# Moving w_out's pieces, the opening chain reads and the last pair's sums in a fused attention and two-MLP kernel

### What is the reference?

```python
def _attn_ref(q, k, v):            # factor = 4, scale = 1/sqrt(D)
    q_d, k_d, v_d = means of q, k, v over groups of 4 positions
    out_d = softmax(scale * q_d @ k_d.T) @ v_d
    out_up = np.repeat(out_d, factor, axis=2)
    mask = np.abs(pos[:, None] - pos[None, :]) < factor
    scores = np.where(mask, scale * q @ k.T, -1000000.0)
    return out_up + softmax(scores) @ v

def _moe_ref(x, w1, w2, w3, w_out):      # d_ff = 768
    h = np.maximum(np.maximum(x @ w1, x @ w2), x @ w3)
    return h @ w_out

def _moe2_ref(x, w_in, w_out):           # d_ff = 2048
    h = x @ w_in
    return np.maximum(0.01 * h, h) @ w_out
```

### Which lines change?

It does four things.

- The sixteen pieces no longer start at position 34 with 2.8 positions between them, but stand at listed positions from 45.3 to 77.6.
- One unit's group sums on VectorE (item "D") stand 0.15 later, behind the items of another unit.
- The four reads of the chains that open chunks 1 and 2 go from VectorE to ScalarE (`open_chain`), with a semaphore of their own.
- For the last quad, VectorE makes the sums that GpSimd made; four of its seven products get another order of high and low parts; the last output is summed in two halves, and the last stores are issued from SyncE and ScalarE, two of them with half the rows.

```diff
-PIECE_AT, PIECE_EVERY = 34, 2.8
+PIECE_AT = (45.3, 47.1, 49.6, 51.4, 53.9, 55.9, 58.4, 60.3, 62.2, 64.8, 66.9, 69.3, 71.3, 73.4, 75.4, 77.6)
@@ first_phase
-            put(s_at - {4: 4.0, 7: 1.95, 9: 2.1}.get(u, 1.5), ("D", u + 2))
+            put(s_at - {4: 4.0, 7: 1.95, 9: 1.95}.get(u, 1.5), ("D", u + 2))
...
-        at = PIECE_AT + PIECE_EVERY * n
-        put(at - 2.0, ("LP", n))
-        put(at, ("PP", n))
-        put(at + 1.2, ("PH", n))
-        put(at + 2.2, ("PL", n))
-        put(at + 2.3, ("PS", n))
+        low = PIECE_AT[n]
+        put(PIECE_AT[n - 2] + 1.5 if n > 1 else low - 4.0, ("LP", n))
+        put(low - 1.5, ("PP", n))
+        put(low - 0.6, ("PH", n))
+        put(low, ("PL", n))
+        put(low + 0.1, ("PS", n))
@@
-G_ORDER = (0, 5, 1, 4, 3, 2, 6)
+G_ORDER, G_ENDING = (0, 5, 1, 4, 3, 2, 6), (0, 5, 4, 2, 3, 1, 6)
+def g_order(quad):
+    return G_ENDING if quad == NQT - 1 else G_ORDER
+def reads_by_scalar(quad):
+    return quad and quad % NQ == 0
@@ SyncE
+        def store_output(queue, a, j, m=None):
+            rows = out[a * KT * P:(a + 1) * KT * P, (NCH - 1) * CH + j * HALF:(NCH - 1) * CH + (j + 1) * HALF]
+            src = chain_sum[:, 1] if (a, j) == (1, 0) else o_stage[:, 2 * a + j]
+            if m is None:
+                rows = rows.rearrange("(m p) t -> p m t", p=P)
+            else:
+                rows, src = rows[m * P:(m + 1) * P], src[:, m]
+            queue.dma_start(rows, src).then_inc(last_stored, 16)
...
-            store_outputs(NCH - 1)
-            sp.wait_ge(out_stored, 16 * 4 * NCH)
+            sp.wait_ge(final, FINALS * (NCH - 1) + 3)
+            store_output(nc.sync, 0, 0)
+            sp.wait_ge(final, FINALS * (NCH - 1) + 4)
+            store_output(nc.sync, 1, 0)
+            sp.wait_ge(final, FINALS * (NCH - 1) + 6)
+            store_output(nc.sync, 0, 1, 1)
@@ GpSimd
-                token_sums(quad)
+                if quad + 1 < NQT:
+                    token_sums(quad)
...
-            pool.wait_ge(chain_read, reads_to(NQT - 1, 0))
+            pool.wait_ge(*reads_done(NQT - 1, 1))
             nc.gpsimd.tensor_tensor(chain_sum[:, 3], chain_sum[:, 3], chain_sum[:, 2], ALU.subtract).then_inc(last_apart, 1)
@@ ScalarE
+            def open_chain(quad, i):
+                c = quad // NQ
+                step = READS[quad][i]
+                n = second_order(quad)[step]
+                act.wait_ge(l2_done, NP * quad + step + 1)
+                act.wait_ge(final, FINALS * c if i else FINALS * (c - 1) + 6)
+                nc.scalar.activation(chain_sum[:, sum_after(quad, n)], chain_bank(chain_of(n)), ACT.Copy).then_inc(chain_opened, 1)
...
+                if c and q == 2:
+                    open_chain(quad - 2, 3)
...
                 copy(quad, 1)
+                if second:
+                    open_chain(quad - 1, 0)
                 copy(quad, 2)
+                if second:
+                    open_chain(quad - 1, 1)
...
                 g_high(quad, 5)
+                if second:
+                    open_chain(quad - 1, 2)
                 leaky(quad, 2)
+                if quad == NQT - 1:
+                    g_high(quad, 4)
+                    g_high(quad, 2)
                 leaky(quad, 3)
-            for n in G_ORDER[2:]:
+            for n in (3, 1, 6):
                 g_high(NQT - 1, n)
+            act.wait_ge(fourth_out, NCH)
+            store_output(nc.scalar, 1, 1)
+            act.wait_ge(final, FINALS * (NCH - 1) + 5)
+            store_output(nc.scalar, 0, 1, 0)
@@ VectorE
-                if quad:
+                if quad and not second:
                     read_chain(quad - 1, 0)        # and so for reads 1, 2 and 3
...
             last = NQT - 1
+            y00, y11, y01, y10 = g_raw[last % 2]
+            dve.wait_ge(g_raw_ready, 4 * last + 3)
+            dve.wait_ge(g_split, NP * last)
+            nc.vector.tensor_tensor(t_raw[:, 0], y11, y01, ALU.subtract).then_inc(t_sums_last, 1)
+            dve.wait_ge(t_sums_last, 1)
+            nc.vector.tensor_tensor(t_raw[:, 2], t_raw[:, 0], y00, ALU.add).then_inc(t_sums_last, 1)
+            nc.vector.tensor_tensor(t_raw[:, 1], y01, y00, ALU.subtract).then_inc(t_sums_last, 1)
+            g_low(last, 4)
+            g_low(last, 2)
+            dve.wait_ge(g_raw_ready, 4 * last + 4)
+            nc.vector.tensor_tensor(t_raw[:, 3], y10, t_raw[:, 2], ALU.subtract).then_inc(t_sums_last, 1)
+            g_low(last, 3)
             g_low(last, 1)
-            g_low(last, 4)
-            g_low(last, 3)
-            g_low(last, 2)
             read_chain(last, 0)
...
-            nc.vector.tensor_tensor(o_stage[:, 1], chain_bank(2), o_stage[:, 1], ALU.add).then_inc(final, 1)
+            for m in range(2):
+                nc.vector.tensor_tensor(o_stage[:, 1, m], chain_bank(2, m), o_stage[:, 1, m], ALU.add).then_inc(final, 1)
```

More of the change, by code:

```diff
@@ L432 @@
 READS = [[step for step, n in enumerate(second_order(quad)) if not ends_chain(quad, n)] for quad in range(NQT)]
+def reads_by_scalar(quad):
+    return quad and quad % NQ == 0
 def reads_to(quad, i):
-    return 4 * quad - quad // NQ + i
+    chunk, q = divmod(quad, NQ)
+    if reads_by_scalar(quad):
+        return 4 * (chunk - 1) + i
+    return 4 * (quad - max(0, chunk - (q == 0))) - chunk + i
 def read_before(quad, step):
@@ L577, in build @@
         out_stored = sem("out_stored")
+        last_stored = sem("last_stored")
         zeroed = sem("zeroed")
@@ L593, in build @@
         t_sums = sem("t_sums")
+        t_sums_last = sem("t_sums_last")
         x2_split_pool = sem("x2_split_pool")
@@ L650, in build @@
         chain_read = sem("chain_read")
+        chain_opened = sem("chain_opened")
         final = sem("final")
@@ L806, in chain_bank, with reads_done @@
             return (att_ps[:, 0:2], att_ps[:, 2:4], mlp_all[:, 0:2])[i][:, m, 0:HALF]
+        def store_output(queue, a, j, m=None):
[6 more added lines that the diff above has]
+            queue.dma_start(rows, src).then_inc(last_stored, 16)
+        def reads_done(quad, i):
+            return chain_opened if reads_by_scalar(quad) else chain_read, reads_to(quad, i)
         def apart_bank(m=slice(0, 2)):
@@ L834, in g_made @@
                 return g_raw_ready, 4 * quad + {0: 1, 5: 2, 1: 4}[n]
+            if quad == NQT - 1:
+                return t_sums_last, {4: 1, 2: 2, 3: 3, 6: 4}[n]
             return t_sums, 4 * quad + {4: 1, 3: 2, 2: 3, 6: 4}[n]
@@ L1011, in store_outputs @@
             def store_outputs(c):
-                ends = c == NCH - 1
-                for a, j, count in ((0, 0, 3), (1, 1, 0), (1, 0, 4), (0, 1, 5)) if ends else ((0, 0, 5), (0, 1, 6), (1, 1, 0), (1, 0, 7)):
+                for a, j, count in ((0, 0, 5), (0, 1, 6), (1, 1, 0), (1, 0, 7)):
                     if count:
@@ L1019, in store_outputs @@
                     rows = out[a * KT * P:(a + 1) * KT * P, c * CH + j * HALF:c * CH + (j + 1) * HALF]
-                    src = chain_sum[:, 1] if ends and (a, j) == (1, 0) else o_stage[:, 2 * a + j]
-                    sp.dma_start(rows.rearrange("(m p) t -> p m t", p=P), src).then_inc(out_stored, 16)
+                    sp.dma_start(rows.rearrange("(m p) t -> p m t", p=P), o_stage[:, 2 * a + j]).then_inc(out_stored, 16)
             for quad in range(NQT):
@@ L1041, in _ @@
                     load_tokens(c + 1)
-            store_outputs(NCH - 1)
-            sp.wait_ge(out_stored, 16 * 4 * NCH)
+            sp.wait_ge(final, FINALS * (NCH - 1) + 3)
[4 more added lines that the diff above has]
+            store_output(nc.sync, 0, 1, 1)
+            sp.wait_ge(out_stored, 16 * 4 * (NCH - 1))
+            sp.wait_ge(last_stored, 16 * 5)
         @block.gpsimd
@@ L1172, in first_difference @@
             def first_difference(c):
-                pool.wait_ge(chain_read, reads_to(NQ * (c + 1) - 1, 2))
+                pool.wait_ge(*reads_done(NQ * (c + 1) - 1, 2))
                 nc.gpsimd.tensor_tensor(chain_sum[:, 0], chain_sum[:, 1], chain_sum[:, 0], ALU.subtract).then_inc(sums_apart, 1)
@@ L1217, in _ @@
             nc.gpsimd.tensor_tensor(chain_sum[:, 1], o_stage[:, 2], chain_sum[:, 3], ALU.subtract).then_inc(last_apart, 1)
-            pool.wait_ge(chain_read, reads_to(NQT - 1, 3))
+            pool.wait_ge(*reads_done(NQT - 1, 3))
             nc.gpsimd.tensor_tensor(o_stage[:, 3], o_stage[:, 2], chain_sum[:, 2], ALU.subtract).then_inc(fourth_out, 1)
@@ L1557, in outputs @@
                     pe.wait_ge(w2_loaded[quad % 2], 16 * (quad // 2 + 1))
-                pe.wait_ge(g_split, NP * quad + G_ORDER.index(n) + 1)
+                pe.wait_ge(g_split, NP * quad + g_order(quad).index(n) + 1)
                 opens, apart = begins_chain(quad, n), quad == NQT - 1 and n == 6
@@ L1564, in outputs @@
                 elif quad == NQT - 1 and n == 5:
-                    pe.wait_ge(chain_read, reads_to(quad, 3))
+                    pe.wait_ge(*reads_done(quad, 3))
                 elif not opens:
@@ L1570, in outputs @@
```

(17 more changed lines are left out.)

### What did one profiled run look like?

How to read it: one execution, slowest core, us unless ns; L and a number is a source line. 1 busy time by engine, 2 the same in 40 slices (tenths; PEclk the granted TensorE clock), 3 DMA queues, 4 the chain that set the end, 5 groups by cost and what they waited for, 6 DMA issues and landing times. The chain is left out here.

```text
span 747.9 us, 14948 instructions
## 1 busy us (share of the span) xinstructions
PE 725.4 (97%) x5724; PEld 689.0 (92%) x5724; DVE 576.8 (77%) x860; ACT 379.1 (51%) x868; POOL 315.5 (42%) x349
## 2 busy tenths in 40 slices
PE   8999999999999999999999999999999999999995
PEld 7898989878888889999999999998999998999995
DVE  6877788779676573666949999999777799767766
ACT  4675655645454423433555665654544564455341
POOL 3887133234433453341236466455322445242225
PEclk9999999999999999999999999999999999999999
DMA  8552536586765433212576967698876676867732
GB/s 282 192 201 89 166 94 198 178 269 193 210 206 170 127 106 110 85 58 85 170 292 235 400 236 296 254 383 297 341 265 249 226 279 247 319 222 279 276 110 84
DMA packets 81909, 158.50 MB, mean 212 GB/s; under 512 B 7824, under 2 KB 68240, under 8 KB 75696
## 3 DMA queue, kind: packets, MB, share of 16 engines
q1 hardware_dynamic: 81840, 157.57, 60.5%
HBM read 118.75 MB, written 38.80 MB: 211 GB/s over the span
## 5 line engine op out<-in xcount | busy, mean ns | idle before, releaser
L1394 PE MATMUL mlp_ps<-x_hi,wa_lo 128*128 128x288 f32 (+1 forms) x288 | 101.1, 351 | 3.5 <-DVE h_raw L2056 1.5
L1396 PE MATMUL mlp_ps<-x_hi,wa_hi 128*128 128x288 f32 (+1 forms) x288 | 97.2, 338 | 0.0
L1395 PE MATMUL mlp_ps<-x_lo,wa_hi 128*128 128x288 f32 (+1 forms) x288 | 97.2, 337 | 0.0
L2209 DVE TENSOR_TENSOR h_last_b<-wa_raw,h_last_a 128x384 fp32r<-128x384 f32 x72 | 74.7, 1054 | 1.3 <-ACT h_last_a L1869 0.7
L1582 PE MATMUL att_ps<-h_last_a,wa_hi 128*128 128x384 f32 x192 | 64.5, 336 | 3.0 <-DVE wa_raw L2221 2.4
L1584 PE MATMUL att_ps<-h_last_a,wa_hi 128*128 128x384 f32 x192 | 64.2, 334 | 0.0
L1583 PE MATMUL att_ps<-h_last_b,wa_hi 128*128 128x384 f32 x192 | 64.2, 334 | 0.0
L1394 PEld LDWEIGHTS mlp_ps<-x_hi,wa_lo 128*128 128x128 f32 x288 | 54.0, 188 | 10.0 <-DVE h_raw L2056 1.9
L1143 POOL TENSOR_TENSOR piece<-piece 128x128 f32<-128x128 f32 x64 | 36.5, 591 | 56.0 <-DMA piece<-in_w_out 54.7
L1869 ACT ACTIVATE h_last_a<-wa_raw 128x384 fp32r<-128x384 f32 x96 | 48.6, 520 | 21.0 <-POOL wa_raw L1166 10.5
L1396 PEld LDWEIGHTS mlp_ps<-x_hi,wa_hi 128*128 128x128 f32 x288 | 54.1, 188 | 4.3
(11 more groups left out here) (250 smaller groups left out, 2330.3 us busy)
## 6 DMA issues: line engine op xcount, KB each, us to landing
wa_hi<-w_scratch SPq DMA_DIRECT2D x24, 1792.0 KB, 9.1
u_even<-u_scratch SPq DMA_DIRECT2D x8, 1792.0 KB, 7.3
u_odd<-u_scratch SPq DMA_DIRECT2D x8, 1792.0 KB, 7.1
kq_in<-in_kq_whole SPq DMA_DIRECT2D x12, 608.0 KB, 5.3
w_scratch<-piece_hi SPq DMA_DIRECT2D x16, 448.0 KB, 3.7
w_scratch<-piece_lo SPq DMA_DIRECT2D x16, 448.0 KB, 4.5
u_scratch<-u_even SPq DMA_DIRECT2D x4, 1792.0 KB, 8.2
u_scratch<-u_odd SPq DMA_DIRECT2D x4, 1792.0 KB, 9.2
```

What stands on the lines that cost most here:

```text
L1394: nc.tensor.matmul(ps, wlo, xhi, start=(n == 0), stop=False)
L1395: nc.tensor.matmul(ps, whi, xlo, start=False, stop=False)
L1396: last = nc.tensor.matmul(ps, whi, xhi, start=False, stop=(n == len(pairs) - 1))
L2209: nc.vector.tensor_tensor(g_tile(1, quad, n), g_source(quad, n), g_tile(0, quad, n).bitcast(F32), ALU.subtract).then_inc(g_split, 1)
```

### What were the times without the change?

| | us |
|---|---|
| median of 3 executions | 753.33 (749.63 to 753.5) |
| profiled execution, its own time | 750.55 |
| span of the profiled execution | 747.9 |
| TensorE matmul busy | 725.4 (97%) |
| TensorE weight load busy (overlaps) | 689.0 (92%) |
| VectorE busy | 576.8 (77%) |
| ScalarE busy | 379.1 (51%) |
| GpSimd busy | 315.5 (42%) |
| TensorE idle: 0 to 100 us | 5.98 |
| 100 to 200 us | 4.83 |
| 725 to 748 us | 8.71 |

### Did it help?

Run time stayed within half a per cent, up by 0.38%.

The change makes the kernel slower: 753.78 us against 750.58, each the median of 21 executions, a ratio of 1.0038 with a 95% interval of 1.0024 to 1.0052, or about 2.9 us. The forecast was 748.7 us, with a range of 745.0 to 752.5; it was taken off 753.33, the median of three executions of before, which was 2.8 us too high. So the time was missed by 5.1 us and the gain by over 7. The profiled execution took 755.04 us with a span of 753.1, 5.2 us over the span of before; it is the slowest of the 21, so its rows tell where the time goes and its span somewhat overstates how much.

A forecast was written before the change was run, and what follows sets the result against it. TensorE, busy 725.4 of 747.9 us, sets the time, so only its idle time and the stretch after its last matmul can shrink: 1.9 + 0.8 + 1.2 + 0.7 = 4.6 us, to 748.7 us, range 745.0 to 752.5.

The forecast's parts named there:

- The pieces: First phase: later w_out pieces remove TensorE's 1.22 us wait (1.2 us) and half its 1.52 us wait at 163.00 (0.7).
- The strongest counter-case: Sixteen crowded pieces and ScalarE's in-order chain-read waits stall TensorE at five or six places, about 1 us each; near 755 us.
- faster-by-0.5%: Outcome case for the whole kernel: faster by over 0.5%, chance 0.58.
- within 0.5%: Outcome case for the whole kernel: time within 0.5% of before, chance 0.37; slower had 0.05.
- The end: Last pair: VectorE's subtractions no longer wait for GpSimd's sums, so the first chain read starts about 2 us sooner: 1.9 us.
- The stores: After the last matmul: half the bytes behind the final sum and a second queue give 0.8 us.
- a price that the forecast named: At the end: the GpSimd chain behind the first reads may eat some of the gain; no size given.
- The chain reads: Opening reads of a chunk moved to ScalarE: nothing TensorE waits for, as its waits there come before them: 0.

The follow-up runs named there:

- the variant without that wait: The change with high parts of pieces 3 and 8 moved, and GpSimd's first last-quad subtraction waiting for one read less: 749.78 us, 0.9994 of the kernel before.

### Why was the forecast wrong?

The change was expected to gain 4.6 us and lost 2.9. The main cause is a stall of the first phase: with the new positions of w_out's pieces TensorE waited 7.2 us near 201 us, and then ran at half clock for six more, which cost 2.8 us, 10.0 us together in the profiled execution. With the pieces back at their old positions and the rest of the change kept the kernel took 747.44 us, under the kernel before (750.02 beside it); with the pieces alone moved it took 756.09, through two shorter stalls at the same places.

- **The pieces, forecast as a gain of 1.9 us.** This is the step that failed. The forecast took two waits that stood behind a piece, 1.22 and 1.52 us, counted what their leaving gives, and put the price of the new positions at nothing. Those waits did leave. But it asked only which engine time the pieces took from TensorE's helpers, not how long a piece takes from one use of its buffer to the next. Two buffers hold the raw pieces and low parts; from one high part out of a buffer to the next it took 14.6 us at the place of the stall, 6.9 of them from the issue of a store until it had landed. The old plan gave such a buffer 5.6 positions (groups of matmuls), the new one 3.8 to 4.7. The one buffer for high parts had 2.8 and got 1.8 to 2.6; it made the second stall, 2.7 us at 168 us, behind a store that landed in 7.2 us. The engines work in order, so a late piece holds up what stands behind it.
- **What shows it.** With the one high part moved behind the operation that TensorE needed, the long wait was gone and the time 748.32 us. With a second one moved too it was 749.23 us, no better, and waits of 1.7 to 2.05 us stood in other places, one of them behind VectorE's subtraction of a late piece. With pieces spaced evenly, 5.0 positions for a buffer and the last piece as late as in the change, the kernel took 746.84 us, with the new end and sums' place and the chain reads on VectorE. The same kernel with the old positions took 746.67 us, 0.9940 and 0.9955 of the kernel before beside each: even without the stall, later pieces did not gain the 1.9 us measurably.
- **What made the store slow.** A load of 608 KB stood just ahead of it in the queue. With that load behind it the store landed in 3.4 us, but the next load ran beside the big one and landed 4.8 us after issue in place of 3.4, and the wait only fell to 5.3 us.
- **The strongest counter-case.** The forecast named it in the right place, pieces that are crowded, with a time of 755 us, but as five or six waits of 1 us, and left faster-by-0.5% at 0.58. It was one long wait or two shorter ones, and such waits cost twice: as idle time and as low clock. How long a wait must be is not settled by these runs: after 2.72 us the clock stayed full in the profiled execution of the change, while in those of variants it fell after waits of 2.88, 2.54 and even 2.16 us. The time slower by 0.38% fell into the case "within 0.5%", which had 0.37.
- **The end, forecast at 1.9 us for the sums.** Right in size: the 2.16 us wait is gone, and the new end alone measured 748.09 us, 2.3 us (1.4 to 3.4) under before by its ratio. The reason given was wrong, and in that the size was lucky. The forecast let VectorE's subtractions wait for GpSimd's sums. They did not wait; three of them took 4.75 us beside GpSimd and would have taken about 1.6 without it. When GpSimd's next subtraction was put back beside VectorE's new sums, one sum took 2.09 us instead of 0.56 and TensorE again waited 1.2 us.
- **The stores, forecast at 0.8 us.** Wrong as a sum. 6.45 us from the last matmul to the end became 6.46. The last sums waited 0.79 us for GpSimd's chain of three subtractions, a price that the forecast named and did not count. In the variant without that wait it was 5.9 us. Halving the last store by itself gave little, since it landed in 3.4 us against 3.7: the other half goes out beside it, and the DMA engines were busy without a pause for some 3 us either way.
- **The chain reads, forecast at 0.** Right: 746.67 us with them back on VectorE, 747.44 without, with intervals that overlap almost wholly.
- **The sums' place, not counted.** It removed a wait of 1.19 us at 95.5 us. On its own it measured 1.0 us less, with zero just inside the interval. The wait was in the trace of before and the move in the diff, and the forecast did not bring the two together.

### What carries over to other kernels?

When background work moves within a plan, follow one buffer around its loop, with the time to landing of its store and its load, and compare that with the distance between two uses at the narrowest pair, not on average. Do it for every buffer on the way, also for one that has no second copy. Where such work stands in an in-order engine ahead of something that the critical engine needs, its lateness becomes that engine's wait. Moving the item behind it can take the costly wait away, here 5.5 us for one item, but the lateness stays, and a second item moved gained nothing. A wait of several microseconds on TensorE is to be priced with the slow matmuls behind it, here 2.8 us on 7.2.

An engine without idle time may still be held up by another. Before a stretch is called a wait, compare the durations of the same operation with and without its neighbour at work.

### What was not expected of the hardware?

- Halving the last store's bytes hardly brought its landing closer: 3.4 us after issue against 3.7, with other stores under way at the same time and the DMA engines at 355 to 372 GB/s.
- The same wait of TensorE of 2.16 us near the end was followed by the lower clock in one kernel's profiled execution (0.57 in the 2 us behind it, in the one with the pieces alone moved) and not in another's (1.00, in the kernel before).
- A VectorE addition of two SBUF tensors of 128x384 took 2.09 us beside a GpSimd subtraction of 128x768, and 0.56 us without it. The Trainium skill ("GPSIMD Engine Reference", Specifications) says that GpSimd shares its SBUF interfaces with VectorE, with contention for VectorE instructions with two SBUF inputs; the trace agrees, with these two numbers.
